# Attention, dense layer and routed experts in one kernel: the start of TensorE's program, and the place of two VectorE instructions

## The edit

It has three parts. TensorE's wait for the identity (`s_id`) moves in front of the first transpositions and its wait for VectorE's constants (`s_gm`) behind them, and there are 24 transpositions where there were 20. VectorE's program before the loop takes the first inverses ahead of `q_rest(1, 1)`, the maximum of T4 ahead of `k_rest(1, 1)`, and leaves that of A1 where it was. At the end of the dense layer the low part of the third weight pair moves from in front of `t_lo_out(17)` to behind `logits_out(16)`.

```diff
             q_rest(0, 0)
             maxes(0, first_group)
+            inverses(0, 0)
             q_rest(1, 1)
-            inverses(0, 0)
+            maxes(0, second_group[:1])
             k_rest(1, 1)
             dve.wait_ge(s_g, 16)
             dve.sem_inc(s_gc, 1)
             inverses(0, 1)
-            maxes(0, second_group)
+            maxes(0, second_group[1:])
...
-            split_lo(0, star_set, (1, 2))
+            split_lo(0, star_set, (1,))
             t_lo_out(17)
             xt_lo_out(0, XTP0)
             logits_out(16)
-            split_lo(0, star_set, range(3, 7))
+            split_lo(0, star_set, range(2, 7))
             logits_out(17)
...
             pe.sem_inc(slot_done, 1)
+            pe.wait_ge(s_id, 3)
+
+            for n in range(24):
+                T.transpose(ring[:, 0, P * (n % 4):P * (n % 4) + P], ident[:], ident[:])
             pe.wait_ge(s_gm, 2)
-            pe.wait_ge(s_id, 3)
-
-            for n in range(20):
-                T.transpose(ring[:, 0, P * (n % 4):P * (n % 4) + P], ident[:], ident[:])
             pe.wait_ge(qk_lo, 2)
             scores(0, 0, (3, 2, 0))
```

## What the kernel has to compute

```python
scores = q @ k.T / sqrt(64), block-causal mask (blocks of 64 keys)     # 4 batches, 8 heads, 576 x 64
attn   = exp(scores - rowmax) / (rowsum + 1e-9)
x      = (attn @ v) laid out as 2304 rows of 512
h      = x @ w_in                                                       # 2304 x 1024
solu   = h * softmax(h);  ln = (solu - mean) / sqrt(var + 1e-6) * g
x2     = ln @ w_out                                                     # 2304 x 512
expert = argmax(cosine(x2, expert_emb) / tau);  gate = its softmax probability    # 8 experts
out    = gate * (relu(x2 @ w1[expert]) @ w2[expert])
```

## Baseline

| | before |
|---|---|
| median of 3 runs | 658.53 us |
| profiled execution | 654.35 us, span 652.5 us |
| TensorE matmul (PE) busy | 630.4 us, 97% of the span |
| VectorE (DVE) busy | 441.0 us, 68% |
| ScalarE (ACT) busy | 331.9 us, 51% |
| GpSimd (POOL) busy | 225.2 us, 35% |
| chain that ended last | PE 79%, DVE 8%, ACT 6%, issue 4%, DMA 3% |

### Profiler output for the unedited kernel

The page is one execution under the profiler, slowest core; times in us unless marked ns, Lnnn a source line. Parts: engine busy times, 40 slices in busy tenths (PEclk is TensorE's granted clock), DMA queues, the critical chain, the costliest instruction groups (busy, mean ns, idle before and its releaser), DMA issues.

```text
span 652.5 us, 14707 instructions
## 1 busy us (share of the span) xinstructions
PE 630.4 (97%) x4214; PEld 522.2 (80%) x4215; DVE 441.0 (68%) x997; ACT 331.9 (51%) x716; POOL 225.2 (35%) x305
## 2 busy tenths in 40 slices
PE   5999999999999999999999988899999999999996
PEld 4888888888888888878888776678888878887875
DVE  6899898888459898989999868372222272227263
ACT  4888888987444444454444563362122262136252
POOL 4777777776112222121144273111111111111111
PEclk9999999999999999999999999999999999999999
DMA  6334443431301001011014161553311163117240
GB/s 193 95 112 111 132 128 103 121 107 47 131 33 66 32 32 64 32 41 57 33 59 153 32 145 41 187 163 80 130 48 42 39 226 111 48 40 252 84 163 27
DMA packets 33576, 61.02 MB, mean 94 GB/s; under 512 B 9713, under 2 KB 10865, under 8 KB 33410
## 3 DMA queue, kind: packets, MB, share of 16 engines
q1 hardware_dynamic: 29458, 49.77, 24.2%
q0 software_dynamic: 3936, 10.51, 4.9%
q10 hardware_dynamic: 144, 0.29, 0.2%
HBM read 47.24 MB, written 13.84 MB: 94 GB/s over the span
## 4 chain that ended last, share of the span: by engine, by line
PE 79%; DVE 8%; ACT 6%; issue 4%; DMA 3%; ACTq 0%; DVEq 0%; POOL 0%; POOLq 0%; SPq 0%
PE H L1469 15%; PE OE L1630 14%; PE HE L1630 13%; PE OUT L1527 13%; PE O L1443 6%; PE ring L1429 6%; PE S L1411 4%; PE HTP L1624 2%; ACT prob L644 2%; PE TR L1547 2%; DMA raw<-in_w 2%; PE S L1403 1%; ACT wx L738 1%; DVE wx L1271 1%; PE XTP L1608 1%
## 5 line engine op out<-in xcount | busy, mean ns | idle before, releaser
L1630 PE MATMUL OE<-wx,t_hi 128*128 (+1 forms) x320 | 103.3, 404 | 3.1 <-DVE t_lo L1292 1.9
L522 POOL TENSOR_SCALAR prob<-prob,rinv 128x512 f32<-128x512 f32 (+2 forms) x144 | 91.0, 648 | 41.6 <-DVE rinv L894 41.4
L1630 PE MATMUL HE<-wx,x_hi 128*128 (+1 forms) x320 | 101.1, 397 | 0.5 <-DVE x_lo L1287 0.3
L644 ACT ACTIVATE prob<-S,nmax 128x512 f32<-128x512 f32 (+2 forms) x144 | 77.8, 563 | 28.8 <-DVE nmax L879 27.9
L1026 DVE SCALAR_TENSOR_TENSOR dot<-x,emb_b 128x512 bf16<-128x512 f32 x120 | 90.6, 789 | 0.0
L1527 PE MATMUL OUT<-wx,t_hi 128*128 128x512 f32 x288 | 89.4, 391 | 1.0 <-DVE t_lo L1016 1.0
L1469 PE MATMUL H<-wx,x_hi 128*128 128x512 f32 x288 | 81.0, 403 | 0.6 <-ACT prob L644 0.3
L787 ACT ACTIVATE scr<-HE 128x512 f32<-128x512 f32 x40 | 23.9, 597 | 92.7 <-PE HE L1630 91.5
L1630 PEld LDWEIGHTS OE<-wx,t_hi 128*128 128x128 f32 x320 | 57.1, 188 | 15.5 <-issue 4.2
L1630 PEld LDWEIGHTS HE<-wx,x_hi 128*128 128x128 f32 x320 | 58.5, 188 | 12.5 <-issue 0.7
L1292 DVE TENSOR_TENSOR t_lo<-HTP,t_hi 128x512 fp32r<-128x512 f32 x40 | 27.6, 690 | 59.1 <-ACT t_hi L792 59.1
(11 more groups left out here) (208 smaller groups left out, 1220.8 us busy)
## 6 DMA issues: line engine op xcount, KB each, us to landing
raw<-in_w SPq DMA_DIRECT2D x40, 512.0 KB, 4.9
x_rows<-x SPq DMA_DIRECT2D x18, 256.0 KB, 2.3
k_raw<-in_kT SPq DMA_DIRECT2D x15, 288.0 KB, 3.2
vm<-in_v_main SPq DMA_DIRECT2D x16, 256.0 KB, 2.5
wraw<-in_w_moe SPq DMA_DIRECT2D x16, 256.0 KB, 3.3
x_rows_ahead<-x SPq DMA_DIRECT2D x14, 256.0 KB, 2.1
q_raw<-in_qT SPq DMA_DIRECT2D x16, 144.0 KB, 3.0
q_raw<-in_qT SPq DMA_DIRECT2D x16, 128.0 KB, 2.7
```

What stands on the lines that cost most here:

```text
L522: nc.gpsimd.tensor_scalar(p, p, rinv[:, r:r + 1], 1.0, ALU.mult, ALU.mult).then_inc(norm_done, 1)
L644: nc.scalar.activation(to, scores_of(name), ACT.Exp, bias=nmax[:, r:r + 1], accum_out=psum_[:, r:r + 1]).then_inc(exp_done, 1)
L1630: mm = T.matmul(to, x[:, k, :], wx[:, bass.ds(par, 1), part, chunk, :].rearrange("p o n -> p (o n)"), start=(first and n == 0), stop=(last ...
```

## On the chip

New time over old: 0.9959, so close to no change.

| | before | after |
|---|---|---|
| median (22 runs each) | 658.03 us | 655.84 us |
| lowest and highest run | 654.98, 660.61 | 652.54, 658.30 |
| ratio, 95% interval | | 0.9959 (0.9945 to 0.9973) |
| profiled execution | 654.35 us, span 652.5 us | 655.59 us, span 653.9 us |
| PE busy | 630.4 us | 634.3 us |

The medians differ by 2.2 us. The two profiled executions show the opposite, 1.4 us more span for the changed kernel, so the profiles cannot be read by their ends.

The account below looks back on a forecast made before the run. PE, busy 97% of the span, bounds the kernel; only its idle time or overlong warming transpositions can be saved. 1.2 us at the start plus 1.0 us at the dense layer's end, 2.2 of 658.5 us, gives 656.3 us, range 653.8 to 658.8.

Parts of the forecast that it names:

- Earlier first scores: Kernel start: 24 transpositions from 2.1 us end at 7.4 us, level with q's low part; scores start about 1.0 us earlier.
- The maximum of T4, the last row tile, moved ahead in VectorE's program: Kernel start: ends most of ScalarE's 1.24 us wait, but A1's maximum still follows k's low part; counted 0.2 us.
- One low part less in front of the last tile's: Dense layer's end: low part starts at 380.6 instead of 381.7 us, so PE's 1.03 us idle time goes; 1.0 us.
- kept to the end: Whole kernel: both shifts, 1.2 us at the start and 1.0 us at the dense layer's end, are kept.
- The high part that the forecast took as ready at 380.37 us: Dense layer's end: ScalarE's high part was ready at 380.37 us while PE idled 1.03 us for VectorE's low part.
- PE continuous behind it: Behind both shifts: PE is continuous and the routing steps hang on its results, so both shifts are kept.
- The counter-case named in the prediction: Dense layer's end: weight buffer freed 2.3 us later, a later pair's load lands late, PE waits 2.3 us more; 659.6 us.

## Looking back

### Why the prediction was right, and where its sum was off

Forecast were 656.3 us and a gain of 2.2 us; measured were 655.84 us and 2.7 us (1.8 to 3.6). The main cause is the one forecast: TensorE is busy for 97% of the span, and the change takes away two of its delays of about 1 us. The first scores start 1.1 to 1.5 us earlier in the profiles, and an idle stretch of 1.03 us at the end of the dense layer is gone. The parts, "at equal clock" meaning compared at the same mean granted clock, uncertain by about 0.7 us:

- **Earlier first scores, forecast 1.0 us.** Right. The transpositions had been held until 4.11 us by constants that they do not need, and ended 1.1 us after q's low part was ready. With this part alone the first scores came 1.06 us earlier, and 1.02 us of it was still there at 376 us. In the changed kernel's profile it was 1.49 us; there the last transpositions ran at the faster rate, and q's low part was ready at 6.79 instead of 7.35 us because its data had landed earlier. No part of the change touches that load, so this is luck of the execution (7.08 us with the low part put back, 7.17 us with TensorE's part alone). The timed runs with TensorE's part alone do not resolve it (ratio 0.9996, 0.9976 to 1.0016; 0.9 us faster at equal clock). Delaying the scores by 3.0 us with 24 more transpositions made the kernel 2.5 us slower (1.5 to 3.6), 2.9 us at equal clock, so what the first scores gain or lose is carried to the end.
- **The maximum of T4, the last row tile, moved ahead in VectorE's program, forecast 0.2 us.** Right in the trace as far as the exponentials: T4's starts over 1.3 us earlier by it, but that of the next tile, A1, which releases VectorE, only 0.2 us. The runs with this part alone (ratio 0.9988, 0.9972 to 1.0004) do not resolve 0.2 us.
- **One low part less in front of the last tile's, forecast 1.0 us, kept to the end.** The idle stretch of 1.03 us went as forecast. (The high part that the forecast took as ready at 380.37 us was the first half; the second came at 381.23 us and held nothing back.) That all of it is kept is the step that failed: the lead gained in it was 1.1 us in the changed kernel's profile and 0.9 us from 397 us on, and 0.6 us from 397 us on with this part alone. Nor is PE continuous behind it, as the forecast had it: near 417 us it waited 1.6 to 2.9 us in all eight profiles for a gather of rows, which took 5.4 to 6.7 us to land, and there the changed kernel's profile lost 0.27 us more. The counter-case named in the prediction, a later load of the weights whose buffer comes free later, happened at a small size: ScalarE waited 0.16 us for the seventh pair's data at 391.58 us, so VectorE's low part of it, which the routing steps stand behind, came only 0.37 us earlier (392.78 against 393.15 us) where PE was 0.64 us earlier.
- **The clock, which the prediction did not count.** With the low part moved alone the kernel was 2.4 us faster (ratio 0.9964, 0.9948 to 0.9979), more than the idle time can give. In five of the six profiles in which PE idles 1 us or more at that place, the granted clock falls to half there or up to 2 us behind it, for 3 to 7 us; in the two with the low part moved it does not. One such fall costs 1.62 us (17.43 against 15.81 us for the same work); elsewhere falls of the same 3.4 us cost 0.6 to 1.1 us. With the idle stretch lengthened by 2.3 us the kernel took 3.0 us more (1.8 to 4.1) and the mean clock of its runs sank from 0.9942 to 0.9919.

The Trainium skill, page "TensorE: Matmul & The Clock Gate", section "What's actually happening", says that "the default state is throttled, and activity releases the throttle". The profiles here agree: the clock is at 0.50, the lower of its two levels of 1.2 and 2.4 GHz, only behind stretches in which PE idled in part or had ended its work, and the first transpositions of every execution start 0.21 us apart where later ones start 0.11 us apart.

How much of the 2.7 us is clock stays open, and that the measured gain lies so near the forecast one is in part luck. At equal clock the change is worth 1.6 us, uncertain by 0.5; the sum of its parts there is 2.2 us. That comparison is with runs of the kernel before from other sessions, which were 0.7 us faster in the mean than those beside the changed kernel, whose clock is not on record. Its mean clock, 0.9950, is hardly above the 0.9942 of those runs. Moving the low part alone raised the clock (0.9966), but putting it back in the changed kernel did not lower it (0.9948), and in both profiles with the low part moved a fall came instead near 418 us, behind the wait for gathered rows. Whether the earlier start makes an early fall, between 12 and 23 us, more likely isn't shown either: two of the three profiles with it had one, and three of the five without. The two with it lasted 6.8 us instead of 3.4 and took 1.9 us of lead instead of 0.6 to 1.0. Both of those kernels had VectorE's new order too. All three profiles with that order had an early fall, and two of the five without; with the earlier start alone none came. So few profiles do not settle which of the two, if either, brings it on.

### What to carry to other kernels

Warming work has an end as well as a start: compare the time when it ends with the time when the first real operand is ready, and let it wait for nothing but its own input. When TensorE is continuous, look in the engine that feeds it for work placed in front of a short piece that TensorE waits for, and before moving that work ask which buffer it frees and who loads into it. For differences of half a per cent do not compare the ends of two profiles; compare leads at the same instructions, stretch by stretch, with the granted clock of each stretch beside them.

### What the runs showed of the hardware

- Profiles of kernels that differ in a few instructions had from none to three falls of TensorE's granted clock to 0.50 while it had work, near 12 to 23 us, 383 to 391 us and 418 to 429 us, each behind a place where PE idles in part. About half of the variance of a kernel's runs goes with the mean clock: 0.37 us for each 0.001, over a range of 0.988 to 1.000.
- In the first microseconds the record says 1.00 although PE is slower: in the changed kernel the first transpositions start 0.21 us apart, and from 5.5 us on 0.11 us apart. The rate of the instructions is the better witness there.
- The rate rose after different amounts of the same work: the 24 transpositions took 4.44 us in the changed kernel and 5.38 us with TensorE's part alone, and the 20 took 4.39 us before, 4.05 us with VectorE's order alone and 4.53 us with the low part moved alone.
- The second block of gathered rows landed 5.39 us after GpSimd's issue before, 5.65 us in the changed kernel, 6.30 us with the low part moved alone and 6.73 us in the changed kernel with the low part put back: from profile to profile the landing of one gather varies by 1.3 us, more than either part of the change is worth.
